# Two scoring steps moved at the seam between attention and mixing

## The diff under test

In the pipeline step k = NC = 6, step B of chunk 5 now stands ahead of step A of chunk 6. Step B of chunk 6 leaves the pipeline and becomes the first of the attention steps that are spread over batch 0's channel mixing; since there are 17 of those now instead of 16, the others land at slightly different places. Nothing that is computed changes.

```diff
     for k in range(NC + 3):
         if k >= 3:
             steps.append(("X", k - 3))
-        if k <= NC:
-            steps.append(("A", k))
-        if 1 <= k <= NC + 1:
-            steps.append(("B", k - 1))
+        a, b = [("A", k)] if k <= NC else [], [("B", k - 1)] if 1 <= k <= NC else []
+        steps += b + a if k == NC else a + b
         if 2 <= k <= NC + 1:
             steps.append(("C", k - 2))
         if k - 3 in WT_AT:
@@
     mix = sum(channel(0), [])
-    attn = [("C", NC)]
+    attn = [("B", NC), ("C", NC)]
     for n in range(NC + 1, NU):
         attn += [("A", n), ("B", n), ("C", n)]
```

## What the kernel has to compute

```python
# attention, per batch and head
state = alpha[t][:, None] * state + outer(k[t], v[t])
y[t] = q[t] @ state
# mixer, x is (B, 768, 384)
h = relu(x.transpose(0, 2, 1) @ w_tok1) @ w_tok2
u = x + h.transpose(0, 2, 1)
x = u + relu(u @ w_ch1) @ w_ch2
# experts: per token one of 8, the previous token's where the local gate is at least 0.5
out = p[e] * (relu(x @ w1[e]) @ w2[e])
```

## Baseline

| what | value |
|---|---|
| median of 3 runs | 459.68 us (458.43 to 460.29) |
| profiled execution, own time | 455.96 us |
| span of the profiled execution | 454.0 us |
| granted TensorE clock, mean | 0.986 |
| TensorE matmuls busy | 430.1 us (95%) |
| VectorE busy | 274.1 us (60%) |
| ScalarE busy | 165.0 us (36%) |
| GpSimd busy | 76.2 us (17%) |

### Profiler output for the unedited kernel

How to read it: one execution, slowest core, us unless ns; L and a number is a source line. 1 busy time by engine, 2 the same in 40 slices (tenths; PEclk the granted TensorE clock), 3 DMA queues, 4 the chain that set the end, 5 groups by cost and what they waited for, 6 DMA issues and landing times.

```text
span 454.0 us, 7429 instructions
## 1 busy us (share of the span) xinstructions
PE 430.1 (95%) x2904; PEld 413.5 (91%) x2904; DVE 274.1 (60%) x530; ACT 165.0 (36%) x327; POOL 76.2 (17%) x96
## 2 busy tenths in 40 slices
PE   4998899999999999998999999999999999999993
PEld 3997799999999989988989998978899999999992
DVE  6888625654738443648587775556266595595620
ACT  2323244131422112261344532235256365374320
POOL 2014130030320002003122200203201122103101
PEclk9999999999999999998998999989999999999998
DMA  9999506937073006910311200243668686631001
GB/s 145 210 219 196 88 16 197 220 56 157 19 157 103 3 2 230 386 44 2 107 51 63 95 0 2 87 140 96 219 253 264 234 294 211 198 145 62 19 14 36
DMA packets 76135, 57.22 MB, mean 126 GB/s; under 512 B 52402, under 2 KB 71630, under 8 KB 76096
## 3 DMA queue, kind: packets, MB, share of 16 engines
q1 hardware_dynamic: 72864, 49.98, 42.5%
q0 software_dynamic: 1792, 4.73, 2.8%
q10 hardware_dynamic: 1440, 1.98, 1.4%
HBM read 48.79 MB, written 8.68 MB: 127 GB/s over the span
## 4 chain that ended last, share of the span: by engine, by line
PE 79%; DVE 11%; issue 3%; DMA 2%; POOL 2%; ACT 1%; SPq 1%; DVEq 0%; POOLq 0%
PE bank L1249 22%; PE bank L1251 21%; PE bank L1250 21%; PE bank L1400 3%; DVE route_sb L1154 2%; PE bank L1365 2%; PE bank L1344 2%; PE bank L1497 1%; PE bank L1396 1%; DVE later L1024 1%; DMA qb<-in_q 1%; PE bank L1263 1%; DVE upto L1030 1%; DVE ms L1049 1%; PE bank L1382 1%
## 5 line engine op out<-in xcount | busy, mean ns | idle before, releaser
L1000 DVE TENSOR_TENSOR expert_lo<-expert_raw,expert_hi 128x512 fp32r<-128x512 f32 x96 | 62.1, 684 | 2.8 <-ACT expert_hi L893 1.5
L1103 DVE SCALAR_TENSOR_TENSOR hc_lo<-bank,hc_hi 128x384 fp32r<-128x384 f32 x48 | 26.7, 556 | 47.3 <-ACT hc_hi L878 47.3
L878 ACT ACTIVATE hc_hi<-bank 128x384 fp32r<-128x384 f32 x48 | 23.6, 491 | 86.5 <-PE bank L1251 86.3
L1249 PE MATMUL bank<-ut_hi,wc_hi 128*128 128x384 f32 x144 | 51.6, 358 | 2.1 <-DVE vt L1112 2.0
L1249 PE MATMUL bank<-hc_hi,wc_hi 128*128 128x384 f32 x144 | 49.5, 343 | 0.9 <-DVE vt L1112 0.9
L1251 PE MATMUL bank<-ut_hi,wc_lo 128*128 128x384 f32 x144 | 49.5, 344 | 0.0
L1250 PE MATMUL bank<-ut_lo,wc_hi 128*128 128x384 f32 x144 | 49.4, 343 | 0.0
L1251 PE MATMUL bank<-hc_hi,wc_lo 128*128 128x384 f32 x144 | 48.2, 335 | 0.0
L1250 PE MATMUL bank<-hc_lo,wc_hi 128*128 128x384 f32 x144 | 48.2, 335 | 0.0
L1249 PE MATMUL bank<-expert_hi,hT_hi 128*128 128x384 f32 x128 | 43.8, 342 | 0.2 <-DVE hT_lo L1071 0.2
L1251 PE MATMUL bank<-expert_hi,hT_lo 128*128 128x384 f32 x128 | 43.1, 337 | 0.0
(11 more groups left out here) (177 smaller groups left out, 966.8 us busy)
## 6 DMA issues: line engine op xcount, KB each, us to landing
expert_raw<-in_moe_w SPq DMA_DIRECT2D x16, 1536.0 KB, 7.2
route_sb<-in_moe_w_ch SPq DMA_DIRECT2D x10, 576.0 KB, 5.2
raw_late<-in_moe_w_ch SPq DMA_DIRECT2D x6, 576.0 KB, 4.9
sorted_rows<-yrow SPq DMA_DIRECT2D x16, 193.0 KB, 6.7
ab<-in_alpha SPq DMA_DIRECT2D x12, 192.0 KB, 5.4
kb<-in_k SPq DMA_DIRECT2D x12, 192.0 KB, 5.1
qb<-in_q SPq DMA_DIRECT2D x12, 192.0 KB, 5.2
vb<-in_v SPq DMA_DIRECT2D x12, 192.0 KB, 4.8
```

Of the source, the lines that this page charges most:

```text
L878: a.activation(hc[0][:, s[3], :], src[:, 0:TW], ACT.Relu).then_inc(mix_hi, 1)
L1000: ins = d.tensor_tensor(lo, whole, hi.bitcast(F32), ALU.subtract)
L1103: ins = d.scalar_tensor_tensor(lo, src, 0.0, hi.bitcast(F32), ALU.max, ALU.subtract)
L1249: mm(dst, left[0], right[0], start=start, stop=False)
```

## Expected

Bound before token mixing by a TensorE, VectorE, ScalarE and GpSimd dependency ring, in channel mixing by TensorE alone; 1.31 + 1.53 + 0.3 = 3.1 us on 459.68 gave 462.8 us, range 460.4 to 465.0.

## Timing with the edit

The kernel now needs 2.2% more time.

| | before | changed |
|---|---|---|
| median, 10 runs each | 458.75 us (451.58 to 460.8) | 465.23 us (463.55 to 467.66) |
| span of the profiled execution | 454.0 us | 466.6 us |
| its mean granted clock | 0.986 | 0.971 |
| TensorE matmuls busy | 430.1 us | 437.6 us |

The medians lie 6.5 us apart (1.4% slower). The ratio 1.0216 (95% interval 1.0165 to 1.0267) is larger because it leaves out every run that is more than 1.5% above the fastest of its kernel, and most runs of the kernel before, whose mean clock varies from run to run, fall under that. 462.8 us was forecast, with a range up to 465.0.

A forecast was written before the change was run, and what follows sets the result against it.

The forecast's parts named there:

- The slip of the chain ahead of token mixing: Before token mixing: chunk 6's 12 transposes, moved behind chunk 5's scores, delay chunk 4's outputs and chunk 5's outputs by 1.31 us.
- GpSimd makes the faded state only behind a token weight piece: Before chunk 5's outputs: GpSimd, in program order, subtracts the weight piece (1.27 us), only then makes the faded state (0.84 us).
- chunk 6's scoring sat in TensorE's idle time: Before token mixing: chunk 6's scoring leaves a stretch where it filled TensorE's idle time, so its removal gives nothing back.
- The added work in channel mixing: Channel mixing, TensorE busy 80.00 of 80 us: chunk 6's transposes and scores add 0.44 + 1.09 = 1.53 us, plus exposed wait.
- exposed wait: Channel mixing: chunk 6's longer output step no longer hides the drain of the last token-mixing group, estimated at 0.3 us.
- the other batch 1 steps shift by one to three steps, which I take as zero: Channel mixing: shifted batch 1 steps cost zero, with about a microsecond either way near the end of mixing.
- The rival: Before token mixing: earlier scores or untied faded state save 1.31 us and exposed wait; 461.2 us, no separate chance given.

## Review

### Why the prediction was right in direction and too small

The change costs 6.5 us in the medians (458.75 to 465.23); 3.1 us were forecast. The main cause is about 4 us of added path on TensorE: a chain that slips by about 1.2 us ahead of token mixing, and 3.1 us more in channel mixing, of which 1.3 us were not forecast. Summed up they are 3.9 us when read from time multiplied by mean granted clock, an estimate of the time at full clock: 449.6 us over 49 runs of the kernel before, 453.5 over 12 of the changed one. Traces in which both kernels keep the full clock there agree: with unused transposes in TensorE's waits in both, the time from chunk 3's outputs to batch 1's token mixing is 150.24 us in the changed kernel and 146.00 in the kernel before, 4.2 us apart. The medians of these two variants, 458.84 and 456.18 us, lie 2.7 us apart. The rest, 2.6 us of these medians, is time that TensorE spends at 1.2 GHz behind waits that the change left unbroken. That part depends on how often the kernel before meets the same: in the 49 runs beside the experiments its median was 460.58 us, which would leave 0.8 us for it.

**The slip of the chain ahead of token mixing: right.** The forecast was that moving 12 transposes out of a wait delays chunk 5's outputs by their 1.31 us. With that half of the change alone they start 1.27 us later, relative to chunk 3's outputs. That GpSimd makes the faded state only behind a token weight piece was right too: with that piece moved behind chunk 5's outputs, TensorE's wait shrank from 3.80 to 1.63 us.

**That chunk 6's scoring sat in TensorE's idle time and that taking it out changes nothing there: a step that failed.** It gave nothing back, but taking it out of the idle time was not free. It left one wait of 3.80 us where there had been two short ones (1.2 and 0.8 us), and the shift of the transposes made another of 2.39 us. In the profiled execution the granted clock was 0.50 from 44 to 50 us and from 57 to 67 us, and matmuls that take 0.18 us took 0.32. Filling the two waits with 44 useless transposes, with nothing else changed, brought the kernel from 465.23 to 458.84 us and the mean clock from 0.974 to 0.986. Part of the 6.4 us can be the occasion, since the changed kernel was not run beside this variant. The sum counted only work and waits at a fixed clock.

**Why the clock is worth 7.5 us in one pair of traces and 1 to 3 in the medians.** Between the profiled executions, the stretch from chunk 3's outputs to the first result of token mixing grew by 8.6 us; with the waits filled it grew by 1.1. The kernel before loses its clock here as well, in most executions: with its three shorter waits filled it went from 460.64 to 456.18 us. Its profiled execution (mean clock 0.986) was one of the good ones, the changed kernel's (0.971) one of the worst, so the two spans differ by 12.6 us. The changed kernel has no good ones: its fastest run is 463.55 us, against 451.58.

**The added work in channel mixing: mechanism right, size wrong.** 1.83 us were forecast, 1.53 of matmuls and 0.3 of exposed wait; 3.1 us were measured. The step that failed is "the other batch 1 steps shift by one to three steps, which I take as zero". With 17 steps to spread instead of 16, chunk 9's transposes came to stand directly behind chunk 8's output split, which frees the bank they write, and waited 0.86 us; a mixing group then waited 0.90 us for VectorE, which was behind with chunk 9's scans. The first of these took 2.25 us instead of 1.24, because its new place put it beside GpSimd's work on a channel weight. One old wait of 1.04 us went away. With all those steps back at their old places the scan took 1.23 us, both new waits were gone, and the stretch took 128.43 us instead of 129.22. The 2.3 us that remain over the old 126.12 all lie between token mixing and channel mixing, where chunk 6's scoring then stands directly ahead of its outputs: 1.53 us are the matmuls and 0.33 a new wait for masking, and the last 0.45 was not divided. The 0.3 us of exposed wait did not show in the changed kernel, where TensorE is busy without a gap around chunk 6's scoring. Its own 3.1 us are 1.53 of matmuls and 0.72 of waits (1.76 new, 1.04 gone); the other 0.85 lies where the profile counts TensorE as busy, and its cause stays open.

**Range and rival.** The range ended at 465.0, 0.2 us short. The rival, that the chain would not slip and the first 1.31 us would be saved, did not happen: the scores of chunk 5 started no earlier (5.24 us behind chunk 3's outputs, before and with their half of the change alone), and the chain slipped by 1.27 us.

### What to carry to other kernels

A step that fills a wait on TensorE can be worth more than its own time: before moving it, add up the idle time it leaves unbroken, and if the trace shows the granted clock falling behind waits of that size, price the matmuls behind it at 1.2 GHz. When a program spreads n steps evenly, adding one moves all the others; compare the two lists, and look for a step that lands right behind the one it waits for, and for a VectorE step that comes to run beside a GpSimd one. And where the clock varies from run to run, compare time multiplied by mean clock beside the medians, and do not read the size of an effect from one pair of traces.

### What the runs showed of the hardware that was not expected

- The same wait does not always have the same effect. A wait of 2.39 us ahead of chunk 5's scores was followed by a clock of 0.50 in the changed kernel, and by 1.00 in the run that had only this half of the change. In the run with the weight piece moved, a wait of 1.63 us, 3 us after the clock had come back to 1.00, was followed by another fall to 0.50.
- 49 runs of one unchanged program, the kernel before, spread from 451.89 to 466.12 us, with mean clocks from 0.997 to 0.961, while their time by clock averaged 449.6 with a standard error of 0.2. The Trainium skill, "TensorE: Matmul & The Clock Gate", section "What's actually happening", calls the number of slow matmuls at the start of a kernel run-variable; here the clock varies in the middle of a kernel, and the times spread by 3%. With three waits filled they spread by 1% (452.68 to 456.93 us).
- Transposes of a constant that nobody reads hold the clock too: with 44 of them in the changed kernel it stayed at 1.00 through the two waits, and with 17 of them in the kernel before the median fell by 4.5 us, to 456.18.
- A VectorE scan took longer beside a GpSimd subtraction. Of the changed kernel's 24 scans in attention, 23 took 1.23 us; the one that GpSimd's 128x1152 channel weight overlapped by 1.16 us took 2.25. Of the four 8x384 scans of one line of the routing, the two that such a weight overlapped by 2.6 us took 3.43 and 3.37 us, and the other two 1.0 us.
